# Attention in a fused fp32 kernel: the last 64 queries of both heads of a pair as one score unit

### Which function is being tuned?

```python
def _attn_ref(q, k, v, tau) -> np.ndarray:
    scale = 1.0 / np.sqrt(q.shape[-1])
    scores = scale * np.matmul(q, k.transpose(0, 1, 3, 2))
    thresh = np.max(scores, axis=-1, keepdims=True) - tau
    scores = np.where(scores >= thresh, scores, -1000000000.0)
    scores = scores - np.max(scores, axis=-1, keepdims=True)
    attn = np.exp(scores)
    attn = attn / (np.sum(attn, axis=-1, keepdims=True) + 1e-09)
    return np.matmul(attn, v).astype(np.float32)

def _moe_ref(x, U, V, w_ch1, w_ch2):
    h = x.transpose(0, 2, 1) @ U @ V
    u = x + h.transpose(0, 2, 1)
    return (u + np.maximum(u @ w_ch1, 0.0) @ w_ch2).astype(np.float32)

def _moe2_ref(x, w_val, conv_w, w_out):
    # gate_pre: causal convolution of x by 5 taps a column
    gate = 1.0 / (1.0 + np.exp(-gate_pre))
    return (gate * (x @ w_val) @ w_out).astype(np.float32)
```

### Which lines change?

Four blocks of 128 queries a head give eight units a pair, and the last 64 queries of both heads together are a ninth, the joint unit: 144 units in all. So that its 128 rows can be one stationary operand, the split queries and keys of a pair lie in one row of 4 x 576 + 64 columns, with zeros between the last queries of the first and those of the second head. Here each head's products are summed only where its columns lie: ten products instead of four. The block of rows 384 to 511 has no values of its own: its probabilities and those of the joint unit lie side by side, and the values of both are one product of 192 columns a head. The queues of TensorE, ScalarE and VectorE are written out slot by slot, for nine slots a pair. The new functions follow; small helpers that only give places are left out.

```diff
-Q_START = [0, 128, 256, 384, 480]
-Q_ROWS = [128, 128, 128, 96, 96]
-UNITS = 2 * QB
+BLOCKS_A_PAIR = 5
+JOINT = BLOCKS_A_PAIR - 1
+STEPS = PAIRS * BLOCKS_A_PAIR
+UNITS = 2 * KM + 1
+SCORE_UNITS = PAIRS * UNITS
+OUTPUTS = PAIRS * KM
+PAIR_COLS = 4 * S + TAIL
...
     def weigh_values(pe, m):
...
+                if is_joint(m):
+                    cols = slice(a * TAIL, a * TAIL + TAIL + P)
+                    out, moving = psum[D * a:D * a + D, O_BANK, cols], pt_odd[:, block, cols]
+                else:
+                    out, moving = psum[D * a:D * a + D, O_BANK, 0:P], turned(m)[:, block]
+                mm = nc.tensor.matmul(out, v_block[:, D * a:D * a + D], moving, start=(kb == 0), stop=(kb == KM))
...
     def evac_tails(act, m):
...
+        if is_joint(m):
...
+            nc.scalar.copy(blocks[:, 2 * KM, 0:4:3], turned_tails[:, 0:4:3])
...
+            nc.scalar.copy(blocks[:, 2 * KM + 1, 0:4:3], inverses).then_inc(tail_evac, 1)
...
     def normalise(dve, m):
...
+        if is_joint(m):
+            q0 = PAD + (KM - 1) * P
+            nc.vector.tensor_tensor(x_pair[:, q0:q0 + P], psum[:, O_BANK, ODD], pt_odd[:, inverses, ODD], ALU.mult)
+            for a in range(2):
+                head, cols = slice(D * a, D * a + D), slice(a * (TAIL + P), a * (TAIL + P) + TAIL)
+                done = nc.vector.tensor_tensor(x_pair[head, PAD + KM * P:PAD + S], psum[head, O_BANK, cols],
+                                               pt_odd[head, inverses, cols], ALU.mult)
...
+        def score_last_rows(n):
+            until(pe, probs_done, n - 2)
...
+            pieces = [[(0, 0, 0, HALF), (1, 0, TAIL, TAIL + HALF)],
+                      [(0, 0, HALF, S), (1, 0, TAIL + HALF, S), (1, S - TAIL - HALF, 0, TAIL)]]
+            for h in range(2):
+                products = [(a, start, keys[:, k0:k1]) for a, start, k0, k1 in pieces[h]
+                            for keys in (keys_high(2 * pair + a), k_lo[:, (2 * pair + a) % 6])]
+                for i, (a, start, keys) in enumerate(products):
+                    out = psum[:, 2 * (n % 3) + h, start:start + keys.shape[1]]
+                    mm = nc.tensor.matmul(out, last_rows_apart(pair, a), keys, start=i == 0,
+                                          stop=i == len(products) - 1, skip_group_check=True)
+            mm.then_inc(s_ready, 1)
...
     def tensor(pe):     # what follows the scores of unit n
+        def follow(n):
+            slot = n % UNITS
+            last_pair = n >= SCORE_UNITS - UNITS
+            if slot == 0:
+                tails_of(n - 4)
+                main_of(n - 3)
+            elif slot == 1:
+                values_of(n - 5)
+                main_of(n - 3)
+            elif slot == 2:
+                tails_of(n - 4)
+                main_of(n - 3)
+            elif slot == 3:
+                tails_of(n - 4)
+            elif slot == 4:
+                main_of(n - 4)
+                values_of(n - 5)
+            elif slot == 5:
+                main_of(n - 4)
+                tails_of(n - 4)
+            elif slot == 6:
+                main_of(n - 4)
+                values_of(n - 5)
+                if not last_pair:
+                    main_of(n - 3)
+            elif last_pair:
+                main_of(n - 4)
+                tails_of(n - 4)
+            elif slot == 7:
+                tails_of(n - 4)
+                main_of(n - 3)
+            else:
+                main_of(n - 3)
+                values_of(n - 5)
...
     def vector(dve):
-        for i in range(STEPS):
-            if i > 0:
-                weights(2 * i - 1)
-            if i > 2:
-                normalise(dve, i - 3)
-            maximum(2 * i + 1)
-            weights(2 * i)
-            if i > 0:
-                reciprocal_sums(i - 1)
-            if i + 1 < STEPS:
-                maximum(2 * i + 2)
+        for n in range(1, SCORE_UNITS):
+            slot = n % UNITS
+            if n >= SCORE_UNITS - 4:
...
+            elif slot == 0:
+                maximum(n)
+            elif slot == 1:
+                maximum(n)
+                inverse_of(n - 3)
+                weights(n - 1)
+                normal_of(n - 5)
+                inverse_of(n - 2)
+                weights(n)
+            elif slot == 2:
+                maximum(n)
+                inverse_of(n - 1)
+            elif slot == 3:
+                maximum(n)
+            elif slot == 4:
+                maximum(n)
+                weights(n - 2)
+                weights(n - 1)
+                normal_of(n - 5)
+            elif slot == 5:
+                maximum(n)
+            elif slot == 6:
+                maximum(n)
+                inverse_of(n - 3)
+                weights(n - 2)
+                normal_of(n - 5)
+                weights(n - 1)
+            elif slot == 7:
+                maximum(n)
+                inverse_of(n - 2)
+                weights(n - 1)
+            else:
+                maximum(n)
+                weights(n - 1)
+                normal_of(n - 5)
+                weights(n)
```

More of the change, by code:

```diff
@@ L115, in attention @@
     first_q_in = [sem(f"first_q_in{i}") for i in range(3)]
-    first_q_hi = sem("first_q_hi"); first_q_split = [sem(f"first_q_split{i}") for i in range(3)]
+    first_q_hi = sem("first_q_hi"); first_q_split = [sem(f"first_q_split{i}") for i in range(4)]
     rest_scaled = sem("rest_scaled")
@@ L324, in score_rows @@
         def score_rows(n):
[L325 to L328, removed]
+            pair, block, a = n // UNITS, n % UNITS // 2, n % UNITS % 2
+            if pair == 0 and a == 0:
+                pe.wait_ge(first_q_split[block], 1)
+            if pair == 0 and block == 0:
                 pe.wait_ge(first_k_split, a + 1)
-            elif b == 0:
+            elif block == 0:
@@ L331, in score_rows @@
                 until(pe, split_ready, 2 * pair + a - 1)
             until(pe, probs_done, n - 2)
-            hd, rows = (2 * pair + a) % 6, slice(Q_START[b], Q_START[b] + Q_ROWS[b])
+            hd = 2 * pair + a
+            queries = stored_rows(hd, block)
             for h in range(2):
-                out = psum[0:Q_ROWS[b], 2 * (n % 3) + h, 0:HALF]
+                out = psum[:, 2 * (n % 3) + h, 0:HALF]
                 cols = slice(h * HALF, (h + 1) * HALF)
-                nc.tensor.matmul(out, split[:, hd, 0, rows], split[:, hd, 1, cols], start=True, stop=False)
-                mm = nc.tensor.matmul(out, split[:, hd, 0, rows], k_lo[:, hd, cols], start=False, stop=True)
+                nc.tensor.matmul(out, queries, keys_high(hd)[:, cols], start=True, stop=False)
+                mm = nc.tensor.matmul(out, queries, k_lo[:, hd % 6, cols], start=False, stop=True)
@@ L340, in score_rows @@
             mm.then_inc(s_ready, 1)
-        def transpose_main(m, a):
-            n, rows = 2 * m + a, Q_ROWS[m % QB]
+        def score_last_rows(n):
+            until(pe, probs_done, n - 2)
+            pair = n // UNITS
+            if pair == 0:
+                pe.wait_ge(apart_ready, 1)
+            pieces = [[(0, 0, 0, HALF), (1, 0, TAIL, TAIL + HALF)],
[8 more added lines that the diff above has]
+            mm.then_inc(s_ready, 1)
@@ L344, in transpose_main @@
+        def transpose_main(n):
             pe.wait_ge(probs_done, n + 1)
             until(pe, t_evac, n)
[L347 to L350, removed]
+            for kb in range(KM - 1 if n % UNITS % 2 else KM):
+                mm = nc.tensor.transpose(psum[:, T_BANK, kb * P:kb * P + P], main_keys(n, kb), ident[:])
@@ L390, in run_warm, with turn, main_of, tails_of @@
                 nc.tensor.transpose(psum[:, O_BANK, 0:P], ident[:], ident[:])
+        def turn(n):
+            transpose_main(n)
+            if n == last_unit(step_of(n)):
+                transpose_tails(pe, step_of(n))
+        def main_of(n):
+            if n >= 0:
+                transpose_main(n)
+        def tails_of(n):
+            if n >= 0:
+                transpose_tails(pe, step_of(n))
+        def values_of(n):
+            if n >= 0:
+                weigh_values(pe, step_of(n))
@@ L392, in tensor @@
         pe.wait_ge(ident_ready, 1)
         run_warm(20)
-        score_rows(0)
-        for i in range(STEPS):
-            if i < 2:
-                run_warm(4)
[L398 to L406, removed]
-            if i + 1 < STEPS:
[L408 to L411, removed]
-            if i > 0:
-                transpose_main(i - 1, 0)
-            if i > 1:
-                weigh_values(pe, i - 2)
+        for n in range(SCORE_UNITS):
+            if n % UNITS == UNITS - 1:
+                score_last_rows(n)
+            else:
+                score_rows(n)
+            if n < 4:
+                run_warm(4)
+            if n == SCORE_UNITS - 1:
+                continue
+            follow(n)
@@ L452, in spread_inverse, with evac_main @@
             act.wait_ge(inv_done, m + 1)
+            heads = 1 if is_joint(m) else 2
             until(act, tail_ready, m - 2)
```

(108 more changed lines are left out.)

306 lines of the change are left out of this document (180 added, 126 removed).

### What does the profiler show before the change?

The page is one execution under the profiler, slowest core; times in us unless marked ns, Lnnn a source line. Parts: engine busy times, 40 slices in busy tenths (PEclk is TensorE's granted clock), DMA queues, the critical chain, the costliest instruction groups (busy, mean ns, idle before and its releaser), DMA issues.

```text
span 820.7 us, 17555 instructions
## 1 busy us (share of the span) xinstructions
PE 814.5 (99%) x6922; PEld 773.2 (94%) x6922; DVE 438.5 (53%) x994; ACT 396.2 (48%) x1020; POOL 401.7 (49%) x294
## 2 busy tenths in 40 slices
PE   8999999999999999999999999999999999999998
PEld 7899888989889899999999999999999999998987
DVE  7999999999999864423232322413224123366231
ACT  7999999999999843212111211212212112334232
POOL 5999877888775100190470831905509248057000
PEclk9999999999999999999999999999999999999999
DMA  6454444334432022000000000000000103122221
GB/s 168 114 131 117 116 100 116 99 87 110 105 87 69 15 74 82 26 1 31 1 30 1 1 30 1 1 30 2 30 1 1 56 14 94 59 84 96 82 81 65
DMA packets 28768, 49.37 MB, mean 60 GB/s; under 512 B 5456, under 2 KB 15248, under 8 KB 28688
## 3 DMA queue, kind: packets, MB, share of 16 engines
q1 hardware_dynamic: 25648, 43.18, 19.8%
q10 hardware_dynamic: 3040, 5.08, 1.7%
HBM read 38.81 MB, written 8.85 MB: 58 GB/s over the span
## 4 chain that ended last, share of the span: by engine, by line
PE 96%; POOL 2%; DVE 1%; DMA 0%; issue 0%; SPq 0%; ACT 0%; POOLq 0%; ACTq 0%
PE psum L181 11%; PE psum L833 8%; PE psum L832 8%; PE psum L834 8%; PE psum L819 8%; PE psum L817 8%; PE psum L818 8%; PE psum L338 7%; PE psum L349 7%; PE psum L339 5%; PE psum L1121 2%; PE psum L1122 2%; PE psum L1123 2%; PE psum L1138 2%; PE psum L1139 2%; PE psum L1140 2%
## 5 line engine op out<-in xcount | busy, mean ns | idle before, releaser
L965 DVE SCALAR_TENSOR_TENSOR h_lo<-psum,h_hi 128x288 fp32r<-128x288 f32 x128 | 58.6, 458 | 243.0 <-ACT h_hi L886 243.0
L886 ACT ACTIVATE h_hi<-psum 128x288 fp32r<-128x288 f32 x128 | 52.7, 412 | 254.5 <-PE psum L819 253.8
L819 PE MATMUL psum<-u_split,w_lo 128*128 128x288 f32 x508 | 150.4, 296 | 0.0
L817 PE MATMUL psum<-u_split,w_hi 128*128 128x288 f32 x508 | 150.2, 296 | 0.0
L818 PE MATMUL psum<-u_split,w_hi 128*128 128x288 f32 x508 | 150.0, 295 | 0.0
L1039 POOL TENSOR_TENSOR conv<-x_t,cw 128x576 f32<-128x576 f32 x14 | 16.1, 1153 | 241.0 <-DVE x_t L973 240.4
L584 DVE TENSOR_REDUCE neg_max<-psum 128x1 f32<-128x576 f32 (+1 forms) x160 | 119.2, 745 | 20.2 <-PE psum L339 20.2
L593 DVE SCALAR_TENSOR_TENSOR probs<-psum,thresh,exp_scores 128x576 f32<-128x576 f32 (+1 forms) x160 | 129.3, 808 | 0.0
L435 ACT ACTIVATE exp_scores<-psum,neg_max 128x576 f32<-128x576 f32 (+1 forms) x160 | 118.3, 739 | 0.0
L338 PE MATMUL psum<-qk_split 128*128 128x288 f32 (+1 forms) x320 | 103.7, 339 | 1.2 <-DVE probs L593 0.4
L817 PEld LDWEIGHTS psum<-u_split,w_hi 128*128 128x128 f32 x508 | 95.6, 188 | 0.7
(11 more groups left out here) (135 smaller groups left out, 1917.7 us busy)
## 6 DMA issues: line engine op xcount, KB each, us to landing
qk_raw<-in_qk SPq DMA_DIRECT2D x60, 288.0 KB, 4.3
out<-o_sb ACTq DMA_DIRECT2D x17, 256.0 KB, 2.0
v_main<-in_v SPq DMA_DIRECT2D x16, 256.0 KB, 4.5
w_stage<-in_w SPq DMA_DIRECT2D x16, 256.0 KB, 2.8
conv<-in_w SPq DMA_DIRECT2D x16, 256.0 KB, 2.6
conv_dram<-conv SPq DMA_DIRECT2D x7, 576.0 KB, 2.8
gates<-conv_dram SPq DMA_DIRECT2D x7, 576.0 KB, 3.7
w_val_stage<-in_w_val SPq DMA_DIRECT2D x4, 256.0 KB, 3.1
```

The source lines that it names most:

```text
L817: nc.tensor.matmul(out, w1_hi[:, cols], u_hi[:, half, d], start=(d == 0), stop=False)
L819: mm = nc.tensor.matmul(out, w1_lo[:, cols], u_hi[:, half, d], start=False, stop=(d == DB - 1))
```

### How long did it take before?

| what | before |
|---|---|
| median time, 3 runs | 823.09 us |
| span of the profiled execution, first to last instruction | 820.7 us |
| granted TensorE clock | 1.000 |
| PE busy over the span | 814.5 us, 99% |
| VectorE (DVE) busy | 438.5 us, 53% |
| ScalarE (ACT) busy | 396.2 us, 48% |
| GpSimd (POOL) busy | 401.7 us, 49% |
| row maximum, L584, DVE, x160 | 119.2 us, 745 ns each |
| thresholding, L593, DVE, x160 | 129.3 us, 808 ns each |
| exponential, L435, ACT, x160 | 118.3 us, 739 ns each |
| score products, L338 and L339, PE, x320 each | 103.7 and 89.5 us, 339 and 295 ns each |
| main transposes, L349, PE, x560 | 81.9 us, 263 ns each |
| values, L181, PE, 128 x 128, x1280 | 80.7 us, 268 ns each |

### Faster or slower?

About level: a run takes 0.46% more time than it did.

The changed kernel took 827.18 us (median of 4 runs, 825.84 to 827.83); the kernel before, beside it, 823.11 us. The ratio is 1.0046, with a 95% interval of 1.0032 to 1.0061: 4.1 us or 0.5% slower, where 4.8 us faster was forecast. The span of the profiled execution grew from 820.7 to 826.0 us; that execution's own time was 827.83 us, the longest of the four.

What follows compares the result with a forecast made beforehand. TensorE's issue time was taken to bound the attention stage; scores 0, values 0.19 and transposes about 0.1 made 0.3 us a pair, 4.8 over 16 pairs, so 823.1 became 818.3 us, range 813.5 to 825.0.

Steps and rivals of the forecast that it cites:

- Start and end of the stage keep their fill work; I allow nothing for them.: Attention stage's start and end: TensorE keeps work to fill them, so no gain or loss was counted there.
- every score unit finds the thresholding three units back done: TensorE's score units in the new order: never held up by a thresholding, closest around the two adjoining ones.
- transposes: TensorE's transposes: 50 a pair become 47, 0.4 us gained, widening takes back some 0.25, about 0.1 us a pair left.
- The values term: TensorE's values: two 96-query steps become one of 192 columns, 1.77 us against 1.96, 0.19 us a pair gained.
- the linear step from 128 to 192 columns: Values on TensorE: going on linearly at 0.26 us for each 32 columns, 192 columns take 1.77 us.
- The scores term: TensorE's scores: two units go away, 1.22 us; the joint unit's ten shorter products cost about 1.2; nothing gained.
- The prediction's way to the other side: Attention pairs: paired thresholding or ScalarE delays TensorE some 0.6 us each, 9.6 us in all, about 828 us; slower: chance 0.22.

### Why was the prediction wrong?

**The main cause is one operation's place in ScalarE's queue.** The change moved the cast of the perceptron's weight stage from the last step of a pair to its sixth slot. In the second pair the data arrive only at 37.65 us, 4.83 us after GpSimd had freed the buffer; ScalarE stood 1.94 us, TensorE behind it 1.83 us, and its clock fell to half for about 3.4 us, which cost 1.4 us more. With the cast in the eighth slot and nothing else changed, the kernel took 823.13 us instead of 827.18, level with the 823.00 of the kernel before. The converse holds too: the kernel before with its cast one step earlier went from 823.02 to 824.20 us, and its second pair grew by 1.13 us.

How much of the 4.0 us is the wait and how much the clock is known only in part. The mean granted clock of an execution was under 1.000 in all 4 of the changed kernel and in 20 of 29 of the five kernels with nine slots whose cast waits there (the changed one among them), but in 4 of 27 of the three that differ from the changed kernel by the place of the cast alone and have no such wait. So most of the falls hang on that wait. A fall in the first pair, before that cast, came and went between executions; that the place of the cast bears on it is not shown.

**The step that failed: "Start and end of the stage keep their fill work; I allow nothing for them."** The prediction priced one pair of the steady state and multiplied by 16; it also held that every score unit finds the thresholding three units back done, and did not ask when the moved cast's data land. Thirteen pairs did gain. The other stretches lost, in the profiled execution, 0.3 us before the first unit, 2.35 in the first pair, 2.97 in the second and 1.67 at the end, together 7.3 us, against 2.05 gained.

- First pair: VectorE's adjoining thresholdings come behind two maxima, which is harmless with work in stock, but while the pipeline fills TensorE waits 1.5 us for the first of them. With VectorE's old order in the first four slots the pair fell from 17.98 to 16.07 us (before: 15.63). The whole kernel gained nothing by that alone (827.03 us): the second pair then waited 1.0 us for GpSimd's split and longer for the cast's data. Of the 17.98, about 1.5 us are a fall of the clock: from the sixth unit to the pair's end the same order took 9.74 us with the fall and 8.26 to 8.28 in five kernels without it.
- End: before, the values of a 96-query step (0.98 us) filled TensorE's wait for u, the perceptron's input, to be split in its high and low parts. Joining the last two steps removed that filler and left the joint step's 1.78 us of values to be done inside the perceptron, where a 96-query step's 0.98 us had been. With the joint values moved into the gap the last stretch fell from 34.22 to 32.69 us (before: 32.55).

**The gain of the steady state was real but half the size.** Forecast were 0.3 us a pair, measured 0.16 (17.09 to 16.93). Summed from start to start of each group over eight pairs and divided by eight, the terms are:

| us a pair on TensorE | forecast of the change | before | changed | measured |
|---|---|---|---|---|
| scores | 0 | 6.25 | 5.08 + 1.26 joint | +0.09 |
| values | -0.19 | 3.73 + 1.95 | 3.73 + 1.78 | -0.17 |
| transposes | -0.1 | 5.16 | 5.09 | -0.07 |

The values term was right; the linear step from 128 to 192 columns held (1.78 us). The scores term was mis-sized: the forecast took every ordinary unit at 0.61 us, where the ten of before average 0.625 us and the eight of the changed kernel 0.635; the joint unit, at 1.26 us and not 1.2, costs what the two it replaced did (1.25). So the loss of 0.09 is nearly all in the ordinary units, and what made them 0.01 us longer each was not traced.

**The risk was named too generally.** The prediction's way to the other side was that ScalarE or a paired thresholding might hold TensorE back by 0.6 us in every pair, 828 us. The time came near it, but by luck: in the order as built no pair of the steady state lost anything. That the order has little slack is true: the cast in the ninth slot cost 0.47 us in every pair (829.98 us), and with the thresholdings never adjoining a pair took 18.05 us (842.80 us). So VectorE at 89% and ScalarE at 93% busy beside a full TensorE are off the path only in the order that was profiled. The move of the cast was in the diff, and whether its data would be there was not asked.

**What was right:** TensorE is the bound in the steady state, a maximum, a thresholding and an exponential fewer a pair are not worth their own time, and the order as built keeps TensorE fed there. With the three losses mended (old order in the first four slots, joint values in the gap of the mixing, the second pair's cast in the eighth slot) the change gives 821.75 us, 1.3 us less than before (ratio 0.9985, 0.9976 to 0.9994).

### What carries over to other kernels?

A gain for each round is only half of a forecast: price the first rounds, the last one and each operation that the change moves, above all those that wait for a transfer, by asking when its data land and when the queue will now reach it. A wait in an in-order queue passes to all work behind it, and time won ahead of a transfer whose landing does not move is lost again at it. ScalarE showed 7% of idle time next to a full TensorE and had little room: 0.6 us in the wrong slot cost 0.5 us in every round.

### What did the runs show of the hardware?

- Waits of TensorE of 1.5 and 1.8 us, in stretches of 2 us in which it did little, were followed by a fall of the clock in some executions and not in others of nearly the same kernel: a wait of 1.83 us by a clock of 0.52, one of 1.85 us by 1.00. A fall of about 3.4 us cost 1.5 us in the first pair and 1.4 in the second, measured over the same work with and without it.
- After GpSimd had freed the buffer, the transfer of a weight stage landed after 4.83 us in the changed kernel and after 3.9 us in a kernel with idle transposes added (32.80 to 37.65 us, 32.8 to 36.74).
- A score unit made of ten accumulating products of 288, 224 and 64 columns took 1.26 us, where four of 288 take 0.61 to 0.64 and two such units, with the same columns in all, 1.25; the products of 64 columns came out of it at 0.03 and 0.11 us from start to start (195.63 to 195.66 to 195.77 us).
